# First attention tile: value means split around the scores, masks and exponentials moved ahead of the means' copies

**Profile.** How to read it: one execution, slowest core, us unless ns; L and a number is a source line. 1 busy time by engine, 2 the same in 40 slices (tenths; PEclk the granted TensorE clock), 3 DMA queues, 4 the chain that set the end, 5 groups by cost and what they waited for, 6 DMA issues and landing times.

```text
span 588.0 us, 9122 instructions
## 1 busy us (share of the span) xinstructions
PE 555.4 (94%) x2950; PEld 452.3 (77%) x2951; DVE 404.5 (69%) x889; ACT 287.9 (49%) x570; POOL 68.5 (12%) x141
## 2 busy tenths in 40 slices
PE   4799999999799999899999999999899999999994
PEld 3488878885588888778887777778688888888883
DVE  6647666768532227933347999999877877977883
ACT  4566767676122227712246565645544444544441
POOL 5101100001434400000120000000300000300002
PEclk9689999999899999999999999999899999999998
DMA  9855412490261004510032232200100000100001
GB/s 194 165 116 124 95 55 72 137 322 13 83 254 36 18 18 133 188 19 18 18 90 72 72 107 92 88 0 1 72 2 0 1 0 0 71 0 0 0 0 73
DMA packets 57630, 41.47 MB, mean 71 GB/s; under 512 B 33408, under 2 KB 47744, under 8 KB 57600
## 3 DMA queue, kind: packets, MB, share of 16 engines
q1 hardware_dynamic: 52912, 34.23, 20.7%
q0 software_dynamic: 2464, 6.83, 3.7%
q10 hardware_dynamic: 2224, 0.04, 0.2%
HBM read 38.32 MB, written 6.30 MB: 76 GB/s over the span
## 4 chain that ended last, share of the span: by engine, by line
PE 68%; DVE 15%; ACT 6%; issue 5%; SPq 2%; POOL 1%; DMA 1%; DVEq 1%; POOLq 0%; ACTq 0%
PE bank L1006 15%; PE bank L992 13%; PE bank L949 10%; PE bank L929 10%; PE bank L642 6%; PE bank L717 3%; PE bank L692 3%; DVE w_split_all L1671 3%; ACT act_l L1228 2%; DVE act_r L1658 2%; DVE g_split L1684 2%; DVE act_e L1652 2%; PE bank L722 2%; ACT act_l L1230 2%; PE bank L736 2%
## 5 line engine op out<-in xcount | busy, mean ns | idle before, releaser
L1006 PE MATMUL bank<-w_split_all,g_split 128*128 128x512 f32 x564 | 138.9, 396 | 2.3 <-ACT w_raw L1245 1.6
L992 PE MATMUL bank<-yT,w_split_all 128*128 (+1 forms) x576 | 138.7, 390 | 0.8 <-DVE w_split_all L1671 0.8
L1006 PEld LDWEIGHTS bank<-w_split_all,g_split 128*128 128x128 f32 x564 | 105.6, 189 | 29.2 <-ACT g_split L1238 5.2
L992 PEld LDWEIGHTS bank<-yT,w_split_all 128*128 128x128 f32 x576 | 108.2, 188 | 23.8 <-issue 1.2
L1228 ACT ACTIVATE act_l<-act_e,twos 128x512 f32<-128x512 f32 x48 | 34.8, 724 | 73.3 <-DVE act_e L1652 73.3
L1606 DVE TENSOR_SCALAR h_slot<-bank 128x512 f32<-128x512 f32 x24 | 16.4, 690 | 78.4 <-PE bank L929 78.4
L929 PE MATMUL bank<-e_split,xT_slot 128*128 128x512 f32 x288 | 69.0, 396 | 1.0 <-issue 1.0
L949 PE MATMUL bank<-e_split,hT_slot 128*128 128x512 f32 x288 | 68.5, 393 | 0.0
L929 PEld LDWEIGHTS bank<-e_split,xT_slot 128*128 128x128 f32 x288 | 55.1, 192 | 12.8 <-issue 1.1
L949 PEld LDWEIGHTS bank<-e_split,hT_slot 128*128 128x128 f32 x288 | 53.2, 188 | 10.6
L1222 ACT ACTIVATE act_e<-bank 128x512 f32<-128x512 f32 x48 | 28.6, 595 | 47.8 <-PE bank L992 47.8
(11 more groups left out here) (243 smaller groups left out, 752.2 us busy)
## 6 DMA issues: line engine op xcount, KB each, us to landing
e_raw<-in_moe_w_dram SPq DMA_DIRECT2D x32, 512.0 KB
w_raw<-in_moe_w_in_dram SPq DMA_DIRECT2D x16, 256.0 KB, 2.8
w_raw<-in_moe_w_out_dram SPq DMA_DIRECT2D x16, 256.0 KB, 3.1
k_raw<-in_k_dram SPq DMA_DIRECT2D x6, 512.0 KB, 6.1
q_raw<-in_q_dram SPq DMA_DIRECT2D x12, 256.0 KB, 3.2
v_tile<-in_v_dram SPq DMA_DIRECT2D x12, 256.0 KB, 4.8
x_store<-x_tile SPq DMA_DIRECT2D x12, 256.0 KB, 2.4
v_side<-v_tile SPq DMA_DIRECT2D x8, 80.0 KB, 3.2
```

Source lines behind the costliest of these rows:

```text
L992: last = pe.matmul(bank[:, HIDDEN_BANKS[f % 4], :], w_split(f)[:, wp, 0, c * P:(c + 1) * P], yT[:, yp, c, bass.ds(b * TB, TB)], start=(c = ...
L1006: last = pe.matmul(bank[:, OUT0 + t, :], g_split[:, f % 2, gp, t * P:(t + 1) * P], w_split(f)[:, wp, 1, :], start=(f == 0 and gp == 0 and ...
```

**Old kernel.**

| | us |
|---|---|
| median of 3 runs | 588.34 |
| range | 587.30 to 589.39 |
| profiled execution, its own time | 589.73 |
| its span | 588.0 |
| PE busy | 555.4 (94%) |
| DVE busy | 404.5 (69%) |
| ACT busy | 287.9 (49%) |
| chain that ended last, PE's share | 68% |

**Reference program.**

```
# attention, B=2, H=8, S=768, D=64, block=32, window=16
k_sum = k.reshape(B, H, nb, block, D).max(axis=3)
v_sum = v.reshape(B, H, nb, block, D).mean(axis=3)      # the value means
scores_l = scale * q @ k.T;  scores_s = scale * q @ k_sum.T + log(block)
scores = concat([where(|i - j| < window, scores_l, -1e9), scores_s])
a = softmax(scores);  x = a @ concat([v, v_sum])
# top-1 mixture of experts over x: 1536 tokens, 8 experts, 512 -> 1024 -> 512
# MLP: h = x @ w_in;  g = h * tanh(softplus(h));  out = g @ w_out   (512 -> 2048 -> 512)
```

**Patch.** On TensorE the value means of batch element 0 are made in two parts: tiles 0 to 3 ahead of the scores of tile 0, tiles 4 and 5 behind them. The wait for the side rows' DMA moves from ahead of tile 0's steps to just ahead of its first weighing. On ScalarE the exponentials of the first half of tile 0 come ahead of the copy of the even means and of the second queries; those of its second half come behind the first copy of the main probabilities, as in every later tile. On VectorE both masks of tile 0, and behind them the copy of the odd means, come ahead of eight small setup operations of the gate.

```
@@ -655,11 +655,11 @@
                 for odd in range(2):
                     turn_keys(m, odd, 2 * m + odd)
 
-            def value_means(b, at):
+            def value_means(b, at, tiles=range(T)):
 
                 if b == 1:
                     pe.wait_ge(s["v1_loaded"], 16 * T)
-                for t in range(T):
+                for t in tiles:
                     if b == 0:
                         pe.wait_ge(s[f"v0_loaded{t}"], 16)
                     for odd in range(2):
@@ -668,7 +668,8 @@
                         vt = v_tile[b][:, t, :].rearrange("p (c two d) -> p c two d", two=2, d=D)[:, :, odd]
                         last = pe.matmul(bank[r0:r0 + BLOCK, at, 0:HG * D].rearrange("p (c d) -> p c d", c=NPAIR), mean_w[:, t, :], vt,
                                          start=(t == 0), stop=(t == T - 1), tile_position=(0, r0))
-                last.then_inc(s["vsum_psum"], 1)
+                if t == T - 1:
+                    last.then_inc(s["vsum_psum"], 1)
 
             SB, PM, PS, OB, TBK = 0, 4, 5, 6, 7
             LB, LCOL = LOGIT_AT
@@ -738,7 +739,7 @@
 
             transpose_q(0)
             pe.wait_ge(s["means_made"], 4)
-            value_means(0, OB)
+            value_means(0, OB, range(0, 4))
 
             pe.wait_ge(s["edge_zeroed"], 8)
             pe.wait_ge(s["sides_copied"], 4 * KB)
@@ -746,11 +747,11 @@
             pe.wait_ge(s["sums_spread_act"], 1)
             score(0, 0)
             score(0, 1)
+            value_means(0, OB, range(4, T))
             pe.wait_ge(s["qT_copied"], 1)
             transpose_q(1)
             pe.wait_ge(s["small_loaded"], 32)
             pe.wait_ge(s["probs_padded"], 1)
-            pe.wait_ge(s["vside_loaded0"], 64)
 
             FB = SB + 3
 
@@ -795,6 +796,7 @@
                 if is_first:
                     pe.wait_ge(s["vsum_copied"], 1)
                     pe.wait_ge(s["vsum_copied_dve"], 1)
+                    pe.wait_ge(s["vside_loaded0"], 64)
                 weigh_values(i, 0)
                 if not is_first:
                     if keys_before is not None:
@@ -1092,15 +1094,14 @@
             a.activation(v_side1[:, :].rearrange("p g c n -> p (g c n)"), twos[:, 0:1].broadcast_to([P, T * NPAIR * P]), ACT.Copy,
                          scale=0.0).then_inc(s["side_zeroed1"], 1)
             spread_sums(0)
+            exponents(0, 0)
             keep_even_means(0, 6)
             keep_q(1)
-            exponents(0, 0)
-            exponents(0, 1)
 
             def tile_step(i, is_first=False, more=2, m=None):
                 keep_main(i, 0)
+                exponents(i, 1)
                 if not is_first:
-                    exponents(i, 1)
                     keep_xT(i - 1)
                 keep_main(i, 1)
                 if m is not None:
@@ -1365,6 +1366,11 @@
                 done(d.tensor_tensor(bias[:, m], bias_in[:, 1 - m, :].unsqueeze(1).broadcast_to([P, G, E]),
                                      id_f[:, m, :].unsqueeze(2).broadcast_to([P, G, E]), ALU.mult))
             done(d.tensor_tensor(bias[:, 0], bias[:, 0], bias[:, 1], ALU.add))
+
+            dve.wait_ge(s["masks_made"], 9)
+            masked(0, 0, FIRST)
+            masked(0, 1, FIRST)
+            keep_odd_means(0, 6)
             done(d.tensor_copy(e_num[:, :, :], e_num_i[:, :, :]))
             done(d.memset(onehot[:, :, :], 0.0))
             d.memset(cnt[:, :, :], 0.0).then_inc(s["gate_cleared"], 1)
@@ -1373,11 +1379,6 @@
             done(d.tensor_copy(token_f[:, :].unsqueeze(2), token_of[:, :, 0:1]))
             done(d.tensor_copy(row[:, :], row_i[:, :]))
             done(d.tensor_copy(slot_num[:, :], slot_num_i[:, :]))
-
-            dve.wait_ge(s["masks_made"], 9)
-            masked(0, 0, FIRST)
-            keep_odd_means(0, 6)
-            masked(0, 1, FIRST)
 
             def find_first():
 
```

More of the change, by code:

```diff
@@ L1375, in _ @@
             done(d.tensor_copy(slot_num[:, :], slot_num_i[:, :]))
[L1377 to L1380, removed]
             def find_first():
```

**After the run.**

| | before | after |
|---|---|---|
| median, us | 588.87 (4 runs) | 583.72 (4 runs) |
| range, us | 587.30 to 590.13 | 582.22 to 584.07 |
| profiled execution, its own time, us | 589.73 | 584.07 |
| its span, us | 588.0 | 582.3 |
| mean granted clock of TensorE in it | 0.979 | 0.987 |

The account below looks back on a forecast made before the run. The prediction took the kernel's start to be bound by a chain from TensorE to ScalarE and back, value loads ahead. 588.3 - 2.0 (reordering) - 2.3 (clock) = 584.0 us, range 582.3 to 587.0.

Parts of the forecast that it names:

- The scores can begin at about 17.4 and the exponentials at about 20.3: Tile 0: after tile 3's means at 16.41, scores from about 17.4 to 20.2, first exponentials about 20.3 to 22.1 us.
- The turning begins at 23.4 and the next scores at 24.5: Tile 0 on TensorE: probabilities turned at about 23.4 us instead of 26.1, next scores near 24.5 instead of 26.95.
- The reordering alone gives 2.0 us: Tile 0: the earlier order by itself saves about 2.0 us, after some 0.5 taken off for VectorE's setup.
- The 0.5 us taken off for VectorE's setup: VectorE, tile 0: masks, odd means and small setup operations precede the side copy; some 0.5 us deducted for that.
- The half clock followed the idle stretch, will not recur, and gives 2.3 us: TensorE after idling 24 to 26 us: 6.5 us of half-clock work shrinks by about 3, counted as 2.3.
- That TensorE would be busy nearly without a break: TensorE from 17.4 us on: almost no idle time, so the half-clock stretch was expected not to recur.
- Nothing later is tied to a fixed time: After tile 0: loads follow TensorE's progress and the chain is 68% TensorE, so the gain should carry to the end.
- The strongest way to end slower: Clock at half from 16 us through tile 1, 3 us of work costing double, side copy delayed: 589.5 us.

**Why the prediction was right, and what it had left out.**

The kernel went from 588.87 to 583.72 us; forecast were 584.0, in a range from 582.3 to 587.0.

The main cause: the chain of tile 0, the first attention tile, no longer stands at any of three gates that lay close together, so TensorE turns (transposes) the first probabilities at 21.5 us instead of 26.1 and weighs the first values at 24.4 instead of 28.4. Of this, about half is the earlier order itself, and half is TensorE's granted clock, which fell to 0.50 in tile 0 in both traces of the kernel before and stayed at 1.00 in that of the changed one. The gates are the scores behind the value means of the last value tiles, the first exponentials behind the copies of the means and of the queries, and the wait for the side rows' DMA, which lands at about 24.3. Open only some of them, and the next holds. TensorE's part alone (split means and moved wait) took 586.35 us against 588.06, with TensorE waiting 3.37 us for the exponentials; ScalarE's and VectorE's parts alone took 587.92 us against 588.06; the whole change with only the DMA wait in its old place took 588.31 us against 588.32, with TensorE waiting 4.00 us for that DMA. The moved wait by itself in the old order was not tried; at full clock, the old order had its exponentials ready at 23.7 and waited for the DMA until 24.43, so it could begin the turning at most about 0.7 us earlier by it. Nor were ScalarE's and VectorE's parts tried apart from each other.

The prediction's steps, one by one:

- *The scores can begin at about 17.4 and the exponentials at about 20.3.* They began at 17.25 and 19.5. The start was right; the scores' length, taken as 2.76 us from the row of before, was 1.52, since that row was measured at half clock. The term was mis-sized: a duration read in a slow stretch was carried into a kernel in which that stretch was absent.
- *The turning begins at 23.4 and the next scores at 24.5.* They began at 21.5 and 23.6, earlier for the same reason: scores, means and transposes of the queries ran at full clock. The means of the last two value tiles, counted at 1.07 us each from a row at half clock, took 1.06 together. With that TensorE was done first, and the turning waited 1.08 us for the exponentials, not for TensorE's own work as the sum had it.
- *The reordering alone gives 2.0 us.* With TensorE kept at full clock by idle transposes in every gap, the old order took 586.10 us, so the order is worth about 586.10 - 583.72 = 2.4 us, a little less for the time that the idle transposes cost. In two traces at full clock, tile 0's output came at 32.0 us in the old order, with twelve idle transposes, and at 29.5 in the new: 2.5 us. Between runs of equal mean clock, 0.988 or 0.989, the old order took 586.2 to 587.0 us and the new 583.7, which would make it about 3. The chain of after passes where the prediction had put it: exponentials, even means and query copy on ScalarE, and then the next scores. The 0.5 us taken off for VectorE's setup does not show as a wait: its side copy ended at 24.85 us, and the matmuls that read it began at 25.35, with TensorE busy from 24 to 26 throughout. So 2.0 was low by that much.
- *The half clock followed the idle stretch, will not recur, and gives 2.3 us.* Filling the idle stretches of the old order gave 588.32 - 586.10 = 2.2 us, with every run at a mean clock of 0.987 or more, and 0.976 to 0.988 in the runs of the unchanged kernel beside them. Putting the DMA wait back brought an idle stretch of 4.00 us and behind it a clock of 0.50. The mechanism held, as far as the traces go. That the size held too is in part luck. In the traces both slow stretches together cost 3.9 us (tile 0's output at 35.9 us in the kernel before, and at 32.0 with twelve idle transposes and full clock). The prediction had priced only the later one, and it took the price, read in one execution of 589.73 us, off a median of 588.34; 2.2 us is what is left in the median, with an interval from 1.1 to 3.6. That TensorE would be busy nearly without a break did not: it was busy 0.92 and 0.78 us in the two stretches of 2 us from 20 to 24, and the clock stayed at 1.00. Gaps of 1.1 and 1.2 us with work between them did not lower it, nor did one of 1.8 us in the old order with twelve idle transposes; gaps of 2.2, 2.5, 3.4 and 4.0 us, in the traces of the partial changes and of the kernel before, were followed by half clock. Each of these rests on one trace or two.
- *Nothing later is tied to a fixed time.* It held: tile 0's output came 6.4 us earlier and the last tile's 6.5. The profiled span gained 5.7; the granted clock between 140 and 160 us was 0.83 against 0.91, and it was 0.83 in a second trace of the unchanged kernel as well, so that dip is no effect of the change.
- *The strongest way to end slower, a clock at half through tile 1 and 589.5 us,* was not seen in the four runs of the change: their mean clocks were 0.987 to 0.992. Its terms, 588.3 - 2.0 + 3, give 589.3 us; the delay of the side copy had been given no size.

What the prediction left out is the DMA wait. It spoke of the scores, the exponentials and the copies, and took the turning free at 23.4, which is true only because the change also moves the wait for the side rows from ahead of the turning to ahead of the weighing. In the trace of before that wait never showed, since the exponentials, behind scores made at half clock, were ready later still, at 26.1. The sum came out right, as the line was moved in the diff, but what it hangs on was not named. In the new kernel that DMA, issued last at 20.9 us and 3.3 us under way, lands by this estimate at 24.2, hardly ahead of the first weighing at 24.4, so more reordering ahead of it would gain next to nothing there.

On the clock, the Trainium skill (TensorE: Matmul & The Clock Gate, section "Part 1: The HAM clock gate") says that the array runs at 1.2 GHz after idleness and at 2.4 GHz after sustained work, and that where the step falls varies from run to run of the same kernel. The runs here agree: two traces of the unchanged kernel have their slow stretches at different places, and 50 runs of it beside the experiments lie between 586.46 and 590.94 us.

On the wait, the Trainium skill (DMA: Bandwidth & Descriptors, section "Rules for kernel authors") advises to issue a DMA early and to wait on its semaphore late. The trace agrees: the four side copies are issued at 18.8 to 20.9 us in both kernels and take 3.1 to 3.3 us to land; only the place of the wait moved, and putting it back cost the whole gain.

**What to carry to other kernels.**

Where several waits end within a few microseconds of each other, list every one that gates the same instruction, those that never show in the trace too: a reordering gains only down to the next of them, and each part tried alone can look worthless. Place a wait for a DMA just ahead of its first reader; a look at its landing time tells how far any earlier work may be pulled before it binds. In a kernel's first microseconds count the idle stretches of TensorE and what follows them, and read durations together with the granted clock: here about half of the gain was the clock behind a gap that closed, and a duration taken from a slow stretch was nearly twice what the new kernel needed.

**What the runs showed of the hardware.**

Useless work can pay for itself: 39 transposes of the identity in TensorE's gaps (24 of them took 2.78 us) took 2.2 us off the kernel, with nothing made earlier by them and the granted clock at 1.00 throughout tile 0 in the traced run. The times of the same unchanged kernel bunch near 586.8 and near 590.1 us, with others between, and they go with its mean granted clock (0.988 and 0.979); the first slow stretch, from 17 to 23 us, was present in some launches and absent in others even with the same work ahead of it, and no run here shows what decides that. With the idle stretches filled, the mean clock was 0.987 or more in every run and did not fall in tile 0 of the traced one, yet the ten runs still lay between 584.58 and 588.13 us, so some scatter has another source. Two pieces of it can be seen. The granted clock from 400 to 420 us was 1.00 in two of the eight traces and 0.91 in the others. And in the traced run of that kernel, the slowest of its ten, VectorE waited 1.0 us for the store of an earlier tile before it wrote a tile's output, which no other trace has; the way from the first tile's output to the last one's took 95.4 us there and 94.4 or 94.5 in the others. The rest stays open.
